# Feed-forward passes: the low words of the second half's down operand subtracted on VectorE in place of GpSimd

## The diff under test

GpSimd no longer does the 24 subtractions. VectorE does them: those of steps 0 to 3 in the last step of the pass, behind the low word of that step's first half (`g1_low(n)`) and ahead of the routing operations of that step; those of steps 4 and 5 behind the pass; and the other six between the operations with which VectorE splits weights and inputs and routes the first group. The operands and the order of the work of TensorE and ScalarE stay.

```diff
@@ pool_ff
-        for p in range(len(PASSES)):
-            for f in range(KF):
-                pool.wait_ge(g2_hi_done, p * KF + f + 1)
-                nc.gpsimd.tensor_tensor(g2_lo[:, g2_at(p, f)], g2_raw[:, g2_at(p, f)], g2_hi(p, f).bitcast(F32),
-                                        ALU.subtract).then_inc(g2_lo_done, 1)
@@ dve_pass
+        def g2_low(fs):
+            for f in fs:
+                dve.wait_ge(g2_hi_done, p * KF + f + 1)
+                v.tensor_tensor(g2_lo[:, g2_at(p, f)], g2_raw[:, g2_at(p, f)], g2_hi(p, f).bitcast(F32),
+                                ALU.subtract).then_inc(g2_lo_done, 1)
@@
             if f == KF - 1:
                 g1_low(n)
+            if f == KF - 1:
+                g2_low(range(4))
             if f in DOT_STEPS:
                 DOT_STEPS[f](dve, g, link)
         assert count[0] == LINKS, count
+        g2_low(range(4, 6))
         link, count = linker(dve, first * LINKS)
         if p + 1 < len(PASSES):
             xs_mix(dve, p + 1, range(4))
         dve_yT(dve, first, yT_pass)
+        g2_low(range(6, 8))
...
         dve_partial(dve, first, part_pass)
+        g2_low(range(8, 10))
...
         dve_logits(dve, first)
         dve_choose(dve, first, link)
+        g2_low(range(10, KF))
         dve_seen(dve, first, link)
```

## The computation

```python
y[:, :, t] = scale * q[t] . state_t          # decaying attention over 768 steps, 4 x 8 heads of 64
x = attention output, (3072, 512)
x = ((x @ w_a) * (x @ w_b)) @ w_out          # feed-forward, w_a and w_b (512, 1536), w_out (1536, 512)
logits = x @ w_gate                          # 8 experts, the best one for each token
out[mask] = gate_w * eom * (relu(x[mask] @ w1[e]) @ w2[e])
```

## Where the time went without the edit

| | before |
|---|---|
| median of 3 runs | 998.03 us (997.57 to 998.21) |
| profiled execution | 997.89 us, span 996.1 us |
| granted clock of TensorE, mean | 0.999 |
| PE busy | 986.3 us, 99% |
| DVE busy | 648.1 us, 65% |
| ACT busy | 349.0 us, 35% |
| POOL busy | 153.1 us, 15% |
| chain that ended last | PE 95%, DMA 2%, DVE 1% |

### One profiled run, no edit

The page is one execution under the profiler, slowest core; times in us unless marked ns, Lnnn a source line. Parts: engine busy times, 40 slices in busy tenths (PEclk is TensorE's granted clock), DMA queues, the critical chain, the costliest instruction groups (busy, mean ns, idle before and its releaser), DMA issues.

```text
span 996.1 us, 17342 instructions
## 1 busy us (share of the span) xinstructions
PE 986.3 (99%) x5662; PEld 813.9 (82%) x5663; DVE 648.1 (65%) x1293; ACT 349.0 (35%) x589; POOL 153.1 (15%) x136
## 2 busy tenths in 40 slices
PE   8999999999999999999999999999999999999998
PEld 6898888788888788888887888887888888888886
DVE  4456678778787868778847888585546444445542
ACT  3454455322233522222354222223343333334331
POOL 5770000000001510000141000002222121212211
PEclk9999999999999999999999999999999999999999
DMA  9999983554531534555069532015733515153311
GB/s 360 380 316 292 314 287 144 130 170 159 159 106 52 151 74 148 159 169 159 22 138 240 131 138 74 22 43 173 261 133 132 197 57 192 63 187 127 123 37 38
DMA packets 92087, 155.86 MB, mean 156 GB/s; under 512 B 11125, under 2 KB 58677, under 8 KB 90368
## 3 DMA queue, kind: packets, MB, share of 16 engines
q1 hardware_dynamic: 81488, 115.99, 38.6%
q0 software_dynamic: 5632, 22.30, 6.3%
q10 hardware_dynamic: 4912, 16.87, 5.0%
HBM read 128.88 MB, written 27.05 MB: 157 GB/s over the span
## 4 chain that ended last, share of the span: by engine, by line
PE 95%; DMA 2%; DVE 1%; issue 0%; POOL 0%; SPq 0%; ACT 0%; DVEq 0%; POOLq 0%
PE bank L1563 23%; PE bank L1993 15%; PE bank L2017 15%; PE bank L1522 13%; PE bank L1593 7%; PE bank L1578 7%; PE bank L1549 6%; PE bank L2001 2%; DMA rows<-in_steps 2%; PE bank L651 1%; PE bank L621 1%; PE bank L745 1%; PE bank L665 1%; PE bank L633 1%; DVE probs L579 1%; PE bank L1531 1%
## 5 line engine op out<-in xcount | busy, mean ns | idle before, releaser
L1993 PE MATMUL bank<-w,xe 128*128 (+1 forms) x648 | 158.9, 399 | 0.2 <-issue 0.2
L1993 PEld LDWEIGHTS bank<-w,xe 128*128 128x128 f32 x648 | 119.3, 188 | 27.9 <-issue 1.5
L1364 DVE SCALAR_TENSOR_TENSOR products<-y_sb,gate_row 128x512 f32<-128x512 f32 x192 | 132.2, 688 | 6.2 <-DVE products L1364 0.5
L1563 PE MATMUL bank<-xs_hi,ws_hi 128*128 128x512 f32 x336 | 131.3, 391 | 0.1
L1563 PE MATMUL bank<-xs_lo,ws_hi 128*128 128x512 f32 x336 | 130.8, 389 | 0.0
L1563 PE MATMUL bank<-xs_hi,ws_lo 128*128 128x512 f32 x336 | 130.8, 389 | 0.0
L2017 PE MATMUL bank<-w_hi,hT_hi 128*128 (+1 forms) x208 | 83.7, 402 | 0.1
L2017 PE MATMUL bank<-w_hi,hT_lo 128*128 (+1 forms) x208 | 81.3, 391 | 0.0
L2017 PE MATMUL bank<-w_lo,hT_hi 128*128 (+1 forms) x208 | 81.1, 390 | 0.0
L1722 DVE TENSOR_TENSOR hT_lo<-bank,hT_hi 128x512 fp32r<-128x512 f32 x52 | 33.6, 685 | 72.7 <-ACT hT_hi L1862 72.7
L1563 PEld LDWEIGHTS bank<-xs_hi,ws_hi 128*128 128x128 f32 x336 | 63.0, 188 | 15.2 <-DVE ws_lo L1020 1.4
(11 more groups left out here) (247 smaller groups left out, 1883.4 us busy)
## 6 DMA issues: line engine op xcount, KB each, us to landing
raw<-in_w SPq DMA_DIRECT2D x64, 512.0 KB, 5.9
rows<-in_steps SPq DMA_DIRECT2D x20, 768.0 KB, 7.7
wab_raw<-in_weights SPq DMA_DIRECT2D x48, 256.0 KB, 8.6
ws_raw<-in_weights SPq DMA_DIRECT2D x96, 128.0 KB, 2.9
gate_row<-xT_dram SPq DMA_DIRECT2D x48, 256.0 KB, 3.6
s_kept<-s_both POOLq DMA_DIRECT2D x8, 1024.0 KB, 5.9
ws_hi<-s_kept ACTq DMA_DIRECT2D x16, 512.0 KB, 3.8
ws_lo<-s_kept ACTq DMA_DIRECT2D x16, 512.0 KB, 4.8
```

Of the source, the lines that this page charges most:

```text
L1364: nc.vector.scalar_tensor_tensor(products, y_sb[:, t], 1.0, gate_row[e % GATE_SLOTS], ALU.mult, ALU.mult, accum_out=L3[:, t, e:e + 1]).the ...
L1563: ins = nc.tensor.matmul(to, w[n % 2][:, a, k], x[:, b, k], start=(opens and k == 0 and m == 0), stop=(k == 1 and m == 2), skip_group_chec ...
L1993: ins = nc.tensor.matmul(bank[o], x[:, s, k, :], w[:, bass.ds(half + (k * FE + o * 512), 512)], start=(k == 0 and m == 0), stop=(k == KD - ...
```

## Measured

Slower: a run takes 0.72% more time than it did.

| | before | after |
|---|---|---|
| median | 998.03 us (997.57 to 998.21, 5 runs) | 1004.84 us (1003.70 to 1007.64, 5 runs) |
| profiled execution | 997.89 us, span 996.1 us | 1005.84 us, span 1004.0 us |
| granted clock of TensorE, mean | 0.999 | 0.996 |
| PE busy | 986.3 us | 990.3 us |
| DVE busy | 648.1 us | 650.1 us |

The kernel is slower: the ratio to the time before is 1.0072, with a 95% interval of 1.006 to 1.0083, which is 7.2 us (6.0 to 8.3). The two medians alone are 6.8 us apart.

What follows compares the result with a forecast made beforehand. The prediction took TensorE to bound the kernel where the change acts. Late first matmuls of about 3.0 and 2.6 us in the two passes added 5.6 us to 998.0 us, giving 1003.6 us, range 1002.0 to 1005.2 us.

Steps and rivals of the forecast that it cites:

- That TensorE bounds the passes and has nothing to win: Passes and the blocks behind them: TensorE waits for nothing there, so the move can give it nothing back.
- The place and the length of the two standstills: First down2 behind each pass: its low word comes late, so TensorE stands about 3.0 us, then about 2.6 us.
- The 0.3 us put down from the finished word to the matmul: First down2 behind each pass: semaphore and weight load take about 0.3 us between finished low word and first matmul.
- The second low word: Step 1's subtraction behind each pass: follows 0.6 us behind step 0, hidden by down2(0)'s twelve matmuls.
- the other 20: Later subtractions, behind steps 0 and 1: slack of microseconds, as VectorE waits for TensorE there.
- The sum: Whole kernel: no later TensorE wait could swallow the 5.6 us, so 998.0 + 5.6 = 1003.6 us.
- That relief of VectorE from GpSimd is worth nothing: VectorE freed of GpSimd's traffic: this only lengthens slack and gives TensorE nothing.

## Afterwards

### Why the prediction was right in its mechanism and short in its size

**The main cause.** The low word that TensorE needs first behind each pass now comes from VectorE's queue behind an operation that itself ends late, and TensorE stands for 2.56 us in the first pass and 2.20 us in the second. With the first two subtractions of each pass alone put half a step earlier on VectorE, and the other 20 left as the change has them, the kernel took 997.82 us, a ratio of 0.9999 (0.9989 to 1.0008) to the kernel before. With only the subtraction of step 0 of each pass moved to VectorE, at the place where the change has it, the kernel took 1004.75 us, a ratio of 1.0067 against the change's 1.0072. So one late operation in each pass, two of the 24, gives the whole loss.

**That TensorE bounds the passes and has nothing to win: right.** It had no wait there before, and the kernel with all 24 subtractions on VectorE and none late was no faster than before.

**The place and the length of the two standstills: right, a little long.** Forecast were matmuls 3.0 and 2.6 us late. The first matmul behind the gap starts 2.95 us after the one before it in the first pass and 2.58 us in the second, where 0.23 us is the distance without a wait: 2.72 and 2.35 us late. The 0.3 us put down from the finished word to the matmul is shown by no run: the subtraction of step 0 ends at about 324.97 us (start 324.28, 0.69 us long) and the matmul starts at 325.02, so about 0.05 us. The second low word followed hidden behind the first block, and TensorE waited for none of the other 20, as forecast.

**The sum: this step failed.** It was the lateness of the two first matmuls and nothing else, 5.6 us and 1003.6 us, as if TensorE went on at full speed. The ratio puts the loss at 7.2 us (6.0 to 8.3), so 998.03 x 1.0072 = 1005.2 us, which is the upper end of the range of 1002.0 to 1005.2 us and, unrounded (1005.22), just outside it. The term that the sum put at nothing is TensorE's clock behind a standstill. In the profiled execution matmuls behind each standstill ran at half clock (0.52 from 325 to 328 us, 0.50 from 516 to 519 us), 0.43 us apart in place of 0.23 us. The two stretches lost 4.17 and 4.16 us; in the kernel with only step 0 moved, whose standstills were as long and in whose profiled execution the clock stayed at full, they lost 2.85 and 2.50 us. The term is thus 3.0 us in that execution.

It isn't paid in each: of five executions of the changed kernel three had a mean clock of 0.996 or 0.997 (1004.84 to 1007.64 us), and the two with 0.999 took 1003.70 and 1004.52 us, near the forecast. An estimate from these, three fifths of 3.0 us on top of 5.35 us, gives 7.2 us, but it takes each of the three to have paid in both passes, which a mean clock doesn't show. That it meets the ratio is partly luck, for the clock is not all that differs between executions. Taken together with the kernel with only step 0 moved, the five executions at 0.999 took 1004.3 us on average and the four at 0.996 or 0.997 took 1005.9 us, 1.6 us more; yet one of the five took 1005.77 us, and the kernel before, at 0.999 and above, ran from 997.46 to 1000.47 us. How the 1.6 us between the forecast and 1005.2 us divides into the clock and that spread stays open.

The Trainium skill, "TensorE: Matmul & The Clock Gate", section "What's actually happening", says that a gate halves the engine's clock according to how busy it has lately been, in two levels only, and on a rhythm of its own, so that the moment shifts from run to run. The trace agrees on the two levels (0.50 and 1.00). A shifting moment fits a clock that fell 0.6 us before TensorE resumed in one pass, about 1.4 us after in the other, and in some executions not at all.

What brings the clock down was tried in two ways. With the standstills cut to 0.82 us each, the kernel took 1000.42 us (ratio 1.0022) and no execution of nine had a mean clock below 0.999. With nine extra matmuls, whose result nobody reads, inside the long standstills it took 1003.42 us (ratio 1.0056, 1.0042 to 1.0069), with 0.999 or more in all five. Both fit idleness as the cause, but don't prove it: with long, idle standstills the mean clock was lower in four executions of nine and stayed up in five. The cause of the fall and how often it comes stay open.

**That relief of VectorE from GpSimd is worth nothing: right.** The relief is there, but TensorE doesn't gain by it. Before, GpSimd's four subtractions ran from 324.21 to 329.6 us, beside VectorE's small routing operations. First GpSimd and VectorE before, then VectorE after:

```profile
324.21 5.38 POOL L1053 TENSOR_TENSOR g_lo<-g_raw,g_hi_ring 128x512 fp32r<-128x512 f32 x4 [15.34 <-ACT g_hi_ring L1080]
```
```profile
324.82 1.05 DVE L1286 TENSOR_SCALAR g<-g 128x4 f32<-128x4 f32 x1
325.91 0.18 DVE L1287 RECIPROCAL g<-g 128x4 f32<-128x4 f32 x1
326.12 1.00 DVE L1289 TENSOR_SCALAR g<-g 128x4 f32<-128x4 f32 x1
...
340.74 5.15 DVE L961 TENSOR_TENSOR xs_lo<-xs_raw,xs_hi 128x1024 fp32r<-128x1024 f32 x3
```
```profile
326.90 0.17 DVE L1281 TENSOR_SCALAR g<-g 128x4 f32<-128x4 f32 x1
327.11 0.18 DVE L1282 RECIPROCAL g<-g 128x4 f32<-128x4 f32 x1
327.32 0.17 DVE L1284 TENSOR_SCALAR g<-g 128x4 f32<-128x4 f32 x1
...
343.37 3.49 DVE L961 TENSOR_TENSOR xs_lo<-xs_raw,xs_hi 128x1024 fp32r<-128x1024 f32 x3
```

An operation of 0.17 us took 1.05 us beside GpSimd, and three subtractions 5.15 us in place of 3.49 us. VectorE took on 24 operations of 0.64 us each (two in a row take 1.28 us), 15.4 us, but its busy time rose by 2.0 us only (and by 1.7 us, to 649.8 us, in the kernel without a late word). None of this is on TensorE's path: that kernel took 997.82 us. The Trainium skill, "SBUF — State Buffer", section "SBUF: two separate sides", tells of a port pair that VectorE and GpSimd share and that one of them locks for a whole instruction. The trace fits that: the stretched operations last nearly as long as one of GpSimd's (1.3 us). The reciprocal between them stays at 0.18 us, so not every operation is held up.

### What to carry to other kernels

Where TensorE never waits, relief of another engine gains nothing, and the only question for moved work is when its first result is wanted: place the operation that opens a block by the moment its inputs are ready, not at the end of the queue of the engine that takes it over. Here four operations of 24, the first two of each pass, moved half a step, were the difference between 1004.8 us and 997.8 us. To a standstill of some 2 us behind a long busy stretch add a possible fall of TensorE's clock, here 1.3 and 1.7 us where it fell (4.17 less 2.85 and 4.16 less 2.50), and widen the range to the slow side for it.

### What the runs showed of the hardware

- The granted clock fell to half behind standstills of 2.56 and 2.20 us in one execution, and stayed full behind 2.56 and 2.19 us in another. Behind 0.82 us it stayed full.
- In the second pass the clock fell about 1.4 us after TensorE had gone back to work, so the slow matmuls don't stand right behind the gap that precedes them. In either pass they last for about 3 us (seven matmuls).
- GpSimd's subtractions stretched some of VectorE's tiny operations sixfold (0.17 to 1.05 us) and left others as they were (RECIPROCAL, 0.18 us). All 24 subtractions cost VectorE only 2.0 us more of busy time once GpSimd was out.
